# Half of the first FFN's weights staged and split ahead of its first tile, and ELU as one VectorE operation

## The diff under test

A buffer `stage` for 12 weight chunks is laid over the place of xhi, xlo, ghi and glo, which are first written at the first FFN tile. 16 chunks are loaded ahead of the tile (12 to `stage`, 4 to `raw`) instead of four, and split ahead of it: 12 before the first state update, 4 behind it. The other 16 are split beside the tile in groups at steps 0, 2, 4, 8, 10 and 11. VectorE makes all low parts of these weights; GpSimd makes none. ELU becomes min(exp(h) - 1, relu(h)) in one VectorE operation.

```diff
-FIRST_SPLIT = 4
+FIRST_SPLIT = 16
+STAGED = 12
 def split_at(c, f):
-    return [i for i in (2 * f + 4, 2 * f + 5) if c == 1 and i < 2 * NF]
+    return {0: range(16, 18), 2: range(18, 20), 4: range(20, 22), 8: range(22, 26), 10: range(26, 30), 11: range(30, 32)}.get(f, ()) if c == 1 else ()
...
-        xhi, xlo = sb("xhi", [P, KD, TOK], F32R), sb("xlo", [P, KD, TOK], F32R)
         e = sb("e", [P, 2, TOK])
         g = sb("g", [P, 2, TOK])
+        with nc.sbuf_tensor("stage", [P, STAGED, DM], F32) as stage:
+            pass
+        xhi, xlo = sb("xhi", [P, KD, TOK], F32R), sb("xlo", [P, KD, TOK], F32R)
         ghi, glo = sb("ghi", [P, 2, TOK], F32R), sb("glo", [P, 2, TOK], F32R)
...
+    def w1_raw(i):
+        return stage[:, i, :] if i < STAGED else raw[:, i % 4, :]
+    def w1_loaded(i):
+        return (s_raw[i], 16) if i < STAGED else (s_raw[STAGED + i % 4], (i - STAGED) // 4 * 16 + 16)
```

The sync engine, which issues the loads:

```diff
         def load_weights(chunks):
             for i in chunks:
-                if i >= 4:
+                if i >= STAGED + 4:
                     sp.wait_ge(s_wlo[i % 2], (i - 4) // 2 + 1)
...
-        load_weights(range(2))
+        load_weights(range(4))
         load_gates(1, 0)
-        load_weights(range(2, FIRST_SPLIT))
+        load_weights(range(4, 8))
         load_gates(1, 1)
+        load_weights(range(8, 12))
         load_q(1, 0)
         sp.wait_ge(*level(s_mm, 0, 1, 2))
         load_k(1, 0)
         load_padded_v(0, 1)
         load_v(0, 1)
+        load_weights(range(12, 16))
         sp.wait_ge(s_last, 2)
-        load_weights(range(FIRST_SPLIT, FIRST_SPLIT + 4))
+        load_weights(range(16, 18))
```

ScalarE, high parts:

```diff
-        split_weights(range(2))
+        split_weights(range(4))
         gates(1, 0, True)
-        split_weights(range(2, FIRST_SPLIT))
+        split_weights(range(4, 8))
         gates(1, 1, True)
         nc.scalar.activation(warm[:, 1:2], warm[:, 0:1], ACT.Exp)
+        split_weights(range(8, 12))
         take4(0, 0)
...
         krow_copy(0, 1)
+        split_weights(range(12, FIRST_SPLIT))
+        for i in range(2):
+            act.wait_ge(s_wlo[i], STAGED // 2)
         first_x_split()
```

VectorE, low parts and ELU:

```diff
         def split_weights(chunks):
             for i in chunks:
-                if i % 2 == 0:
-                    continue
...
-            nc.vector.tensor_scalar(es, es, 1.0, -1.0, ALU.min, ALU.add).then_inc(s_m, 1)
-            dve.wait_ge(s_m, nth(c, f + 1))
             dve.wait_ge(s_r, nth(c, f + 1))
-            nc.vector.tensor_tensor(out=gs, in0=gs, in1=es, op=ALU.add).then_inc(s_g, 1)
+            nc.vector.scalar_tensor_tensor(out=g[:, f % 2, :], in0=e[:, f % 2, :], scalar=-1.0, in1=g[:, f % 2, :],
+                                           op0=ALU.add, op1=ALU.min).then_inc(s_g, 1)
...
-        split_weights(range(FIRST_SPLIT))
+        split_weights(range(12))
         state_update(0, 0)
         state_update(0, 1)
+        split_weights(range(12, FIRST_SPLIT))
         first_x_split()
```

More of the change, by code:

```diff
@@ L90, in attention_and_ffn, with attention @@
         blk = whole.enter_context(nc.Block())
-        attention(nc, blk, sb, sem, ffn, PT, ps, qk, fl, vn, w1, x2, ident_d, mask_d)
+        attention(nc, blk, sb, sem, ffn, stage, PT, ps, qk, fl, vn, w1, x2, ident_d, mask_d)
         feed_forward(nc, blk, sem, ffn, rows, ps, w2, x2, out)
-def attention(nc, blk, sb, sem, ffn, PT, ps, qk, fl, vn, w1, x2, ident_d, mask_d):
+def attention(nc, blk, sb, sem, ffn, stage, PT, ps, qk, fl, vn, w1, x2, ident_d, mask_d):
     wts, raw, xs, xo, xhi, xlo, e, g, ghi, glo = ffn
@@ L130, in attention @@
     s_vz = [sem(f"padded_v_loaded{i}") for i in range(2)]
-    s_raw = [sem(f"w1_loaded{i}") for i in range(4)]
+    s_raw = [sem(f"w1_loaded{i}") for i in range(STAGED + 4)]
     s_whi, s_wlo = sem("w1_hi_made"), [sem("w_in_lo_made"), sem("w_out_lo_made")]
@@ L146, in attention @@
     s_last, s_ys = sem("last_column_done"), sem("y_copied")
-    s_h, s_e, s_r, s_m, s_g = (sem(n) for n in ("hidden_done", "e_ready", "relu_ready", "m_ready", "g_ready"))
+    s_h, s_e, s_r, s_g = (sem(n) for n in ("hidden_done", "e_ready", "relu_ready", "g_ready"))
     s_ghi, s_glo = sem("ghi_ready"), sem("glo_ready")
@@ L321, in load_weights @@
             for i in chunks:
-                if i >= 4:
+                if i >= STAGED + 4:
                     sp.wait_ge(s_wlo[i % 2], (i - 4) // 2 + 1)
-                sp.dma_start(raw[:, i % 4, :], w1[chunk_at(i), :, :]).then_inc(s_raw[i % 4], 16)
-        def load_weights_beside(c, f):
-            load_weights(i + 4 for i in split_at(c, f) if i + 4 < 2 * NF)
+                sp.dma_start(w1_raw(i), w1[chunk_at(i), :, :]).then_inc(w1_loaded(i)[0], 16)
         def period(c, h):
@@ L343, in first_period @@
         def first_period():
-            load_weights_beside(1, 0)
             sp.wait_ge(*level(s_mm, 1, 0, 1))
             load_padded_v(1, 0)
-            load_weights_beside(1, 1)
+            load_weights(range(18, 20))
             sp.wait_ge(*level(s_mm, 1, 0, 2))
             load_v(1, 0)
-            load_weights_beside(1, 2)
+            load_weights(range(20, 22))
             sp.wait_ge(*level(s_mm, 1, 0, 3))
             load_gates(1, 2)
-            load_weights_beside(1, 3)
+            load_weights(range(22, 24))
             sp.wait_ge(*level(s_mm, 1, 1, 0))
             load_padded_v(1, 1)
-            load_weights_beside(1, 4)
             sp.wait_ge(*level(s_mm, 1, 1, 1))
             load_gates(1, 3)
-            for f in range(5, 8):
-                load_weights_beside(1, f)
+            load_weights(range(24, 26))
         def second_period():
             load_k(1, 2)
-            load_weights_beside(1, 8)
             load_q(1, 2)
             load_v(1, 1)
-            load_weights_beside(1, 9)
+            load_weights(range(26, 30))
             sp.wait_ge(*level(s_mm, 1, 2, 0))
             load_padded_v(1, 2)
-            for f in range(10, 16):
-                load_weights_beside(1, f)
+            load_weights(range(30, 32))
             load_k(1, 3)
@@ L458, in split_weights @@
             for i in chunks:
-                act.wait_ge(s_raw[i % 4], (i // 4 + 1) * 16)
-                nc.scalar.activation(wts[:, chunk_at(i), 0, :], raw[:, i % 4, :], ACT.Copy).then_inc(s_whi, 1)
+                act.wait_ge(*w1_loaded(i))
+                nc.scalar.activation(wts[:, chunk_at(i), 0, :], w1_raw(i), ACT.Copy).then_inc(s_whi, 1)
         def first_x_split():
@@ L550, in first_period @@
             take5(1, 0)
-            split_weights(split_at(1, 5))
             hidden_copies(1, 6)
@@ L554, in first_period @@
             take6(1, 0)
-            split_weights(split_at(1, 6))
             hidden_copies(1, 7)
@@ L558, in first_period @@
             krow_copy(1, 0)
-            split_weights(split_at(1, 7))
         def second_period():
@@ L567, in second_period @@
             high(1, 9)
-            split_weights(split_at(1, 9))
             ffn_step(10)
@@ L577, in second_period @@
             high(1, 13)
-            split_weights(split_at(1, 13))
             hidden_copies(1, 14)
@@ L651, in k_update @@
                                     op=ALU.mult).then_inc(level(s_k, c, h, l)[0], 1)
-        def split_weights(chunks):
-            for i in chunks:
-                if i % 2:
-                    continue
[L657 to L660, removed]
         def low(c, f):
@@ L701, in period @@
             low(c, f + 6)
-        def ffn_step(f):
-            low(1, f)
-            split_weights(split_at(1, f))
         def first_period():
-            ffn_step(0)
+            low(1, 0)
             k_update(1, 0, 1)
-            ffn_step(1)
+            low(1, 1)
             k_update(1, 0, 2)
-            ffn_step(2)
+            low(1, 2)
             k_update(1, 0, 3)
-            ffn_step(3)
+            low(1, 3)
             k_update(1, 0, 4)
@@ L717, in first_period @@
             keep_last(1, 1)
-            ffn_step(4)
+            low(1, 4)
             low(1, 5)
@@ L725, in first_period @@
             k_update(1, 1, 2)
-            split_weights(split_at(1, 6))
             low(1, 7)
             k_update(1, 1, 3)
-            split_weights(split_at(1, 7))
         def second_period():
-            ffn_step(8)
+            low(1, 8)
             decay_state(1, 0)
-            ffn_step(9)
+            low(1, 9)
             k_update(1, 1, 4)
@@ L737, in second_period @@
             keep_last(1, 2)
-            ffn_step(10)
+            low(1, 10)
             low(1, 11)
@@ L741, in second_period @@
             k_update(1, 2, 1)
-            split_weights(split_at(1, 11))
-            ffn_step(12)
+            low(1, 12)
             k_update(1, 1, 6)
             k_update(1, 2, 2)
-            ffn_step(13)
+            low(1, 13)
             k_update(1, 2, 3)
@@ L847, in split_weights @@
             for i in chunks:
-                if i % 2 == 0:
-                    continue
                 n = chunk_at(i)
                 dve.wait_ge(s_whi, i + 1)
```

(14 more changed lines are left out.)

## The program it belongs to

```python
f = 1.0 / (1.0 + np.exp(-f_logit))
for t in range(S):
    state = f[:, :, t, :, None] * state + np.einsum('bhd,bhe->bhde', k[:, :, t], v[:, :, t])
    y[:, :, t] = np.einsum('bhd,bhde->bhe', q[:, :, t], state)
# x = y as (3072, 384); w_in (384, 2048), w_out (2048, 384)
h = x @ w_in
g = np.where(h > 0.0, h, np.exp(np.minimum(h, 0.0)) - 1.0)     # ELU, first layer
x = g @ w_out
h = np.maximum(x @ w_in2, 0.0)
return h * h @ w_out2
```

## Baseline

| | before |
|---|---|
| median of 3 runs | 1005.48 us (1005.15 to 1005.61) |
| profiled execution | 1005.5 us |
| its span | 1003.7 us |
| TensorE busy | 966.9 us (96%) |
| VectorE, ScalarE, GpSimd busy | 534.9, 390.6, 302.3 us |
| TensorE busy, 0 to 50 / 50 to 100 / 100 to 150 / 150 to 200 us | 35.7 / 44.4 / 44.4 / 45.3 us |
| granted clock, 120 to 130 / 130 to 140 / 160 to 170 us | 0.96 / 0.87 / 0.67 |
| DMA engines busy, 0 to 25 / 25 to 50 us | 0.86 / 0.20 |
| a weight split: ScalarE copy, VectorE subtract, GpSimd subtract (median; fastest) | 0.51; 0.51, 0.92; 0.55, 1.19; 0.99 us |
| VectorE's two operations of ELU, mean over the first FFN beside attention | 0.57 us (TENSOR_SCALAR) and a TENSOR_TENSOR that took 0.69 us at 59.3 us |
| ScalarE idle ahead of take4 (31.4 us) | 4.6 us |

### One profiled run, no edit

The page is one execution under the profiler, slowest core; times in us unless marked ns, Lnnn a source line. Parts: engine busy times, 40 slices in busy tenths (PEclk is TensorE's granted clock), DMA queues, the critical chain, the costliest instruction groups (busy, mean ns, idle before and its releaser), DMA issues.

```text
span 1003.7 us, 27605 instructions
## 1 busy us (share of the span) xinstructions
PE 966.9 (96%) x11972; PEld 823.4 (82%) x11972; DVE 534.9 (53%) x758; ACT 390.6 (39%) x685; POOL 302.3 (30%) x243
## 2 busy tenths in 40 slices
PE   5888888999999999999999999999999999999998
PEld 4777766888888888878787879999999999999997
DVE  5679595676767686766425663333333333333332
ACT  3436542434543443443435443232242332322322
POOL 4547573544545363535332542000000000000000
PEclk9989998999999999999999999999999999999999
DMA  8244323221320313022002322000010010000000
GB/s 262 57 138 123 107 65 96 67 64 39 92 77 22 97 35 96 24 56 71 11 2 95 98 83 72 1 32 32 1 63 0 19 44 0 31 31 0 32 1 31
DMA packets 54187, 56.88 MB, mean 57 GB/s; under 512 B 19520, under 2 KB 46400, under 8 KB 54080
## 3 DMA queue, kind: packets, MB, share of 16 engines
q1 hardware_dynamic: 51376, 44.12, 15.3%
q10 hardware_dynamic: 2704, 11.17, 3.1%
HBM read 45.84 MB, written 9.44 MB: 55 GB/s over the span
## 4 chain that ended last, share of the span: by engine, by line
PE 89%; DVE 4%; issue 3%; ACT 2%; DMA 1%; POOL 0%; SPq 0%; DVEq 0%; POOLq 0%; ACTq 0%
PE ps L1531 8%; PE ps L1530 8%; PE ps L1535 8%; PE ps L1569 7%; PE ps L1568 7%; PE ps L1572 7%; PE ps L1068 6%; PE ps L1180 6%; PE ps L1203 5%; PE ps L1182 5%; PE ps L1189 5%; PE ps L1205 5%; PE ps L1209 5%; PE ps L1130 2%; PE ps L1085 1%
## 5 line engine op out<-in xcount | busy, mean ns | idle before, releaser
L1484 DVE TENSOR_TENSOR g<-g 128x512 f32<-128x512 f32 x96 | 66.8, 696 | 263.9 <-ACT g L1404 263.9
L666 POOL TENSOR_TENSOR glo<-g,ghi 128x512 fp32r<-128x512 f32 x80 | 109.5, 1369 | 235.9 <-ACT ghi L489 235.9
L1404 ACT ACTIVATE g<-ps 128x512 f32<-128x512 f32 x112 | 66.9, 598 | 284.7 <-PE ps L1535 280.4
L1530 PE MATMUL ps<-xhi,wts 128*128 128x512 f32 x336 | 131.9, 393 | 0.7 <-ACT xhi L474 0.7
L1531 PE MATMUL ps<-xhi,wts 128*128 128x512 f32 x336 | 131.9, 393 | 0.0
L1569 PE MATMUL ps<-wts,ghi 128*128 128x384 f32 x380 | 128.9, 339 | 0.0
L1568 PE MATMUL ps<-wts,ghi 128*128 128x384 f32 x380 | 127.6, 336 | 0.0
L482 ACT ACTIVATE e<-ps 128x512 f32<-128x512 f32 x80 | 47.7, 596 | 153.3 <-PE ps L1189 153.2
L1180 PE MATMUL ps<-xhi,wts 128*128 128x512 f32 x240 | 99.0, 413 | 2.1 <-ACT g L483 1.3
L1203 PE MATMUL ps<-ghi,wts 128*128 128x512 f32 x234 | 95.8, 409 | 3.4 <-ACT ghi L489 3.4
L873 DVE TENSOR_SCALAR e<-e 128x512 f32<-128x512 f32 x80 | 45.7, 571 | 96.1 <-ACT e L482 95.9
(11 more groups left out here) (118 smaller groups left out, 1664.4 us busy)
## 6 DMA issues: line engine op xcount, KB each, us to landing
raw<-w SPq DMA_DIRECT2D x64, 192.0 KB, 2.4
q<-qk SPq DMA_DIRECT2D x22, 256.0 KB, 4.0
gate<-fl SPq DMA_DIRECT2D x10, 512.0 KB, 5.3
k<-qk SPq DMA_DIRECT2D x10, 512.0 KB, 3.7
x<-xo ACTq DMA_DIRECT2D x6, 768.0 KB, 3.4
xs<-x ACTq DMA_DIRECT2D x6, 768.0 KB, 4.3
out<-PT SPq DMA_DIRECT2D x24, 192.0 KB, 1.9
v<-vn SPq DMA_DIRECT2D x11, 384.0 KB, 3.5
```

The source lines that it names most:

```text
L666: nc.gpsimd.tensor_tensor(out=glo[:, f % 2, :], in0=g[:, f % 2, :], in1=ghi[:, f % 2, :].bitcast(F32), op=ALU.subtract).then_inc(s_glo, 1)
L1530: nc.tensor.matmul(h, w(0, k), xhi[:, k, :], start=(k == 0), stop=False)
```

## Expected

TensorE was taken to bound the kernel, 967 of 1004 us. Gains of 3.4 + 2.0 + 1.5 + 0.5 us less 1.0 lost gave about 6.4 us, so 999 us, range 993.5 to 1004 us.

## Measured

Change in run time: -0.76%.

The changed kernel takes 998.87 us (median of 6 runs, 996.40 to 1000.85) against 1005.55 us (6 runs, 1005.15 to 1008.13) before: a ratio of 0.9924, 95% interval 0.9906 to 0.9941. The profiled execution took 996.4 us with a span of 994.6 us; it is the fastest of the six, so the trace shows 9.1 us of gain where the medians show 6.7 us.

The account below looks back on a forecast made before the run.

Parts of the forecast that it names:

- The waits for ghi, 3.4 us, go: In the stretch up to 200 us, TensorE's waits for ghi can be gained: 3.4 us.
- 2.0 us of small waits for weights, q and issue: Up to 200 us, TensorE gains most of some 3 us of such small waits; 2.0 us in the sum.
- 1.5 us of clock: Between 120 and 140 us, the clock that sank to 0.87 and 0.96 behind a wait recovers: perhaps 1.5 us.
- 0.5 us after the tile, for the 64 further operations removed: After 200 us TensorE waits for almost nothing, so these removed operations bring 0.5 us at most.
- The wait for q and the low clock behind it stay: The 3.2 us for the q load and the 0.67 clock stay: the load follows the key transposes through the queue.
- Under 1 us lost ahead of the tile: Before state_update, VectorE's twelve splits take 6.6 to 11.2 us against 8.4 us free: no delay or under 1 us.
- The chain exp, activate, high, low, output becomes shorter by one operation: In the first FFN tile, the one-operation ELU shortens this chain; no separate size given.
- GpSimd loses its splits: In the first FFN tile, GpSimd loses 14 splits of about 1.19 us; no separate gain given.
- The rival, slower by loads that hold back the gates and take4: Ahead of the tile, late loads delay first-level transposes 3 us, splits delay state_update 2.8 us: about 1008 us; slower 0.07.

## Looking back

### Why the prediction was right

The forecast was 999 us in 993.5 to 1004, faster; measured were 998.87 us. Its mechanism held in the main: in the first FFN tile VectorE was full (9.93 and 9.96 of 10 us between 80 and 100 us) and TensorE waited behind it, so work that leaves the tile comes back as TensorE time. The main cause of the gain is that the tile lost this work: VectorE's ELU and splits fell from 44.3 to 30.2 us in it, and the tile from 108.5 to 97.8 us. Each half did its share: with the one-operation ELU alone the kernel took 1002.47 us (ratio 0.9959), with the staging of weights alone 1002.56 us (0.9965), and the product of the two ratios is the 0.9924 of the change. What the prediction left out is GpSimd, which was the other engine that TensorE waited for; and within the staging half no run tells the low parts, ScalarE's high parts and the loads apart.

Term by term:

- *The waits for ghi, 3.4 us, go.* They did, all of them.
- *2.0 us of small waits for weights, q and issue.* Mis-sized: all waits of TensorE from 60 to 150 us but the first hand-over fell by 6.8 us, so these brought 3.4 us. Most of that is 2.0 us ahead of two products of q and k, which began 0.10 us after an update of k on GpSimd each time: there TensorE waited for GpSimd, and not for VectorE.
- *1.5 us of clock.* Right: the granted clock had been 0.96 and 0.87 in two stretches of 10 us around the wait of 1.9 us, which is 1.7 us, and is 1.00 there now. With 1.3 us that TensorE no longer waits for a VectorE operation on PT near 154 us, these are most of the tile's 10.7 us.
- *0.5 us after the tile, for the 64 further operations removed.* 0.8 us; no run tests these operations alone.
- *The wait for q and the low clock behind it stay.* They stayed (2.9 us instead of 3.2, clock 0.75 and 0.91 instead of 0.67 and 0.99), but I gave only half of the reason. With the load issued 5.7 us earlier the wait for q went, and the product still stood 1.95 us at a boundary between two blocks of 256 instructions, with the clock at 0.73 and 0.93.
- *Under 1 us lost ahead of the tile.* Mis-sized: 2.4 us. The twelve splits did fit into VectorE's gap, as forecast, at 0.62 us each (7.40 us), and it then even waited 0.76 us for TensorE. What came was not in the sum. TensorE's pause at a boundary between two blocks of instructions grew from 0.31 to 1.63 us, since the transfer of instructions (16,384 bytes; such pauses end 1.1 to 1.6 us after its landing) began 2.85 us instead of 1.46 us after TensorE had entered the block before; with the last four loads held back it began after 1.66 to 1.86 us and the pause was 0.52 to 0.54 us. And an update of xo on VectorE took 1.53 instead of 0.71 us, because GpSimd had started its own just ahead of it. Holding the last four loads back won only 0.5 us of the 2.4: the pause one block earlier was longer then, behind a transfer that began 3.0 us after the entry instead of 1.15, for which the twelve loads staged earlier are the likely, untested reason.
- *The chain exp, activate, high, low, output becomes shorter by one operation.* This step was wrong, though the gain stood in the right place. When VectorE is free the old ELU's first operation ended while ScalarE still made relu, and exp to g took 1.88 us in both kernels. In the tile exp to g did fall, from 4.05 to 2.82 us on average, but by waits in VectorE's queue. And it is VectorE's time that TensorE gets back: with an operation of the same shape on a scratch buffer behind each one-operation ELU, for which nobody waited, exp to g was still 3.01 us, and the tile took 102.3 us, as long as with the old ELU (103.0 us). That kernel as a whole took 1007.95 us, 9.1 us over the change where the old ELU costs 3.7; the further 5 us lie outside the tile, and why is not shown.
- *GpSimd loses its splits.* Listed, with no term of its own, and rightly: with all low parts moved to VectorE in the kernel before, nothing changed (1004.54 us, ratio 0.9991, interval 0.9975 to 1.0007), and with half of the tile's moved back to GpSimd in the changed kernel neither (998.81 us).

The gains were 4 us too small in the sum by the trace and the loss 1.4 us too small; by the medians the error was 0.1 us. That it is so small is luck in part: the two errors work against each other, and the profiled run is 2.5 us faster than the median, so not all of them is an error of the terms. The rival, slower by loads that hold back the gates and take4, had its first link: take4 came 0.6 us later. The state update then waited for TensorE, not for VectorE or ScalarE.

### What to carry to other kernels

Look for the stretch in which a helper engine is full while the bounding engine is not, and price what leaves that stretch at the durations measured in it (the ELU operation cost 0.89 us there and 0.57 us on average), not by the operation's place in a chain: an operation hidden behind another engine's work gives back queue time and no latency. Work moved ahead into an idle gap was free on the engine that does it, and still cost 2.4 us by what it did to others. And where idle time has no releaser, do not take it for one thing: here some of it ended 0.10 us after another engine's operation, and some stood every 256 instructions and ended 1.1 to 1.6 us after a transfer of instructions. Look at both before blaming a wait; a semaphore removed there may only uncover the next limit.

### What the runs showed of the hardware

- TensorE pauses at fixed counts of 256 instructions when these are all short: 0.3 to 2.8 us at a time. Each of the 94 pauses looked at ended 1.1 to 1.6 us after a DMA packet of 16,384 bytes of instructions had landed, and other loads can hold that packet back (begun 2.85 us after the entry into a block, against 1.66 to 1.86 us with four weight loads out of the way). Adding half a block of trivial instructions at the start made the kernel 5.8 us slower by the medians (1001.40 against 995.60 us, its first tile starting at 60.94 us instead of 55.84), adding a whole block put the pauses back in place (997.25 us). Where the code falls in blocks is worth as much here as either half of the change, and it was nobody's intent. Ahead of the first tile there is little but such short products, and most boundaries there show a pause; the stretch was not tried with fewer instructions.
- A VectorE operation with two operands in SBUF stretches when GpSimd works beside it. The same split of 128x384 took 0.55 us with GpSimd idle (four of them from 50.40 us on in the changed kernel, 1.96 us together) and up to 1.19 us on average in the tile when VectorE made all of them. The Trainium skill, "SBUF — State Buffer", section "Who interferes with whom", has the rule, that such an operation and a GpSimd operation that reads SBUF exclude each other; the trace agrees: of two updates that overlap near 24 us, xo on VectorE took 0.71 us when it started first and 1.53 us when GpSimd had. What it does to a sum is less plain: moving 14 splits from GpSimd to VectorE made no difference that could be told (ratio 0.9991, 0.9975 to 1.0007), while the two operations of ELU fell from 29.8 to 18.9 us in the tile.
